# Attention in plain fp32, two heads at a time in two 64-row halves of the array, with broadcast gate rows

## What was changed

Attention leaves the fp32r format. Queries and keys are loaded once, in plain fp32, heads 0 to 3 on partitions 0 to 39 and heads 4 to 7 on partitions 64 to 103, and the scores of two heads (one in each half) are issued one after the other (SCORE). Before INTER, GpSimd scales the queries by the carried factors (CARRIED, `qc`), and INTER and the product with the values add up in the same PSUM banks, so `num` is no longer a buffer that DVE fills. The state lies in the same two halves; STATE uses 64 key columns per head instead of 40. The splits HIGH, LOW, SPLIT_HI, SPLIT_LO and the matmuls of STACK are gone, and so are the matmuls for the exponents.

The exponents are made in another way: the rows `negM` and `carry` are written to memory once, and each unit loads them back as a broadcast, `negB` over 128 partitions (512 KB) and `carB` over two times 40 (160 KB). GpSimd writes the mask into `negB` (ARGS, an AFFINE_SELECT over 128 x 1024), and ACT takes the exponential head by head with a bias (EXPS, eight instructions of 128 x 128). The product of keys and gate weights (KEYS) is on GpSimd in all stages. No fillers remain in the first stage and ahead of it; the six at each group's end stay. The data of a unit are loaded together once the unit two before is finished (`next_unit`). The slots of both tables are new and the pitch of the first stage is 2.

```diff
-HIGH, LOW = (0, 1, 2, 3), (4, 5, 6, 7)
-BESIDE = {HIGH[0]: 0, LOW[0]: 1, HIGH[1]: 1, LOW[1]: 2, HIGH[2]: 2, LOW[2]: 3, HIGH[3]: 3, LOW[3]: 4,
-          KEYS: 1, SCORE0: 3, WEIGH0: 4, INTER: 4, SCORE1: 5, STATE: 5, WEIGH1: 6, FINISH: 6,
-          SPLIT_HI: 6, SPLIT_LO: 7, TRANSPOSE: 8, STACK: 8}
-ALONE_PITCH = 3
+BESIDE = {CARRIED: 0, ARGS: 0, KEYS: 2, EXPS: 1, SCORE: 2, WEIGH: 3, INTER: 3, STATE: 4, GATE: 4,
+          VALUES: 5, FINISH: 5, TRANSPOSE: 7}
+ALONE_ORDER = (VALUES, FINISH, ARGS, EXPS, CARRIED, KEYS, SCORE, GATE, WEIGH, INTER, STATE, TRANSPOSE)
+ALONE_PITCH = 2
...
+        def load_rows(u, s):
+            sp.dma_start(negB[:, s, :], floors_d[dyn(u, 1)].to_broadcast([P, H * P])).then_inc(neg_in[s], 16)
+            for half in range(2):
+                sp.dma_start(carB[half * ROW1:half * ROW1 + D, s, :],
+                             carries_d[dyn(u, 1), half * HALF * P:(half + 1) * HALF * P].to_broadcast([D, HALF * P])
+                             ).then_inc(car_in[s], 16)
+        def next_unit(u, s):
+            sp.wait_ge(y_done, u - 1)
+            load_rows(u, s)
+            load_qk(u, s)
+            load_kvo(u, s)
...
-                mm(ARG[:, :], arg_w[:, q, :], arg_x[:, cols], start=True, stop=False)
-                mm(ARG[:, :], ident_b[:, :], mask_b[:, :].unsqueeze(1).to_broadcast([P, HALF, P]),
-                   start=False, stop=True).then_inc(arg_done, 1)
...
                 for j in range(HALF):
-                    h = half * HALF + j
-                    last = mm(SCO[:, j * P:(j + 1) * P], qk[:, s, 1, h, :], qk[:, s, 0, h, :], start=True, stop=True)
+                    cols = slice(j * P, (j + 1) * P)
+                    for half in range(2):
+                        last = mm(SCO[half][:, cols], qk[rows(half), s, 1, cols], qk[rows(half), s, 0, cols], start=True, stop=True)
...
+            if stage == INTER:
+                pe.wait_ge(qc_done, u + 1)
...
+                        last = mm(num[half][:, j * V1:(j + 1) * V1], qc[rows(half), j * P:(j + 1) * P], state[rows(half), j, :],
+                                  start=j == 0, stop=False, skip_group_check=True)
...
-                if stage in (SCORE0, SCORE1, INTER, STATE, FINISH, STACK, TRANSPOSE):
-                    keep_warm(DNB[1], 2)
-        keep_warm(DNB[1], 5)
...
+            if stage == EXPS:
+                act.wait_ge(arg_done, u + 1)
+                for half in range(2):
+                    if later:
+                        act.wait_ge(num_done, 2 * u - 1 + half)
+                    for j in range(HALF):
+                        h = half * HALF + j
+                        last = go(pT[:, half, j * P:(j + 1) * P], negB[:, s, h * P:(h + 1) * P], ACT.Exp,
+                                  bias=aT[:, dyn(u * H + h, 1)])
+                    last.then_inc(exp_done, 1)
...
+            if stage == CARRIED:
...
+                e.tensor_tensor(qc[0:SPAN, :], qk[0:SPAN, s, 0, :], carB[0:SPAN, s, :], ALU.mult).then_inc(qc_done, 1)
+            if stage == ARGS:
...
+                e.affine_select(rows, rows, [[0, H], [1, P]], ALU.is_ge, low, channel_multiplier=-1).then_inc(arg_done, 1)
```

More of the change, by code:

```diff
@@ L358, in attention @@
                 last.then_inc(sco_done, 1)
             if stage == INTER:
-                pe.wait_ge(state_new, u + 1)
-                pe.wait_ge(high_used, 4 * u + 3)
-                for h in range(H):
-                    last = mm(INT[:, h * V1:(h + 1) * V1], qk[:, s, 0, h, :], state_st[:, h * V1:(h + 1) * V1], start=True, stop=True)
+                pe.wait_ge(qc_done, u + 1)
+                if later:
+                    pe.wait_ge(state_full, u)
+                    if not alone:
+                        pe.wait_ge(num_read, u)
+                    elif q >= 2:
+                        pe.wait_ge(num_read, u - 1)
@@ new lines, in attention @@
+                for j in range(HALF):
+                    for half in range(2):
+                        h = half * HALF + j
+                        last = mm(state_bank(alone)[half * ROW1:half * ROW1 + KC, j * V1:(j + 1) * V1], kw[:, h, :],
+                                  v1[:, h * V1:(h + 1) * V1], start=True, stop=True)
+                last.then_inc(state_done, 1)
+            if stage == VALUES:
+                for half in range(2):
+                    pe.wait_ge(p_done, 2 * u + half + 1)
+                    for j in range(HALF):
+                        h = half * HALF + j
+                        last = mm(num[half][:, j * V1:(j + 1) * V1], pT[:, half, j * P:(j + 1) * P], v1[:, h * V1:(h + 1) * V1],
+                                  start=False, stop=j == HALF - 1, skip_group_check=True)
+                    last.then_inc(num_done, 1)
@@ L623, in _ @@
                 attention(uq, uq, 0, stage, uq > 0, True)
-                if stage == STATE:
+                if stage == GATE:
                     weights_hi(uq, up_in, up_hi, up_raw)
-                if stage == FINISH:
+                if stage == VALUES:
                     weights_hi(uq, dn_in, dn_hi, dn_raw)
@@ L670, in attention @@
-            if stage in (WEIGH0, WEIGH1):
-                half = int(stage == WEIGH1)
-                dve.wait_ge(exp_done, 2 * u + half + 1)
-                dve.wait_ge(sco_done, 2 * u + half + 1)
-                v.tensor_tensor(pT[:, half, :], SCO[:, :], pT[:, half, :], ALU.mult).then_inc(p_done, 1)
-            if stage == KEYS and not alone:
-                keys(dve, v, u, q, gg, later)
-            if stage == INTER:
-                dve.wait_ge(inter_done, u + 1)
-                v.tensor_tensor(num[:, :, :], INT[:, 0:H * V1].rearrange("p (h d) -> p h d", h=H),
-                                cT[:, heads].unsqueeze(2).to_broadcast([P, H, V1]), ALU.mult).then_inc(inter_read, 1)
-                if not alone:
-                    fade(v, heads)
@@ L683, in attention @@
-            if stage == STATE:
+            num = num_banks(q, alone)
+            if stage == WEIGH:
+                dve.wait_ge(sco_done, u + 1)
+                for half in range(2):
+                    dve.wait_ge(exp_done, 2 * u + half + 1)
+                    v.tensor_tensor(pT[:, half, :], SCO[half][:, :], pT[:, half, :], ALU.mult).then_inc(p_done, 1)
+            if stage == STATE:
+                dve.wait_ge(inter_done, u + 1)
+                v.tensor_tensor(state[:, :, :], state[:, :, :],
+                                decay[:, dyn(u, 1), :].rearrange("p u j -> p (u j)").unsqueeze(2).to_broadcast([P, HALF, V1]),
+                                ALU.mult).then_inc(faded, 1)
```

428 lines of the change are left out of this document (173 added, 255 removed).

## The program it belongs to

```python
def _attn_ref(q, k, v, i_gate, f_gate, o_gate):
    for t in range(S):
        m_new = np.maximum(f_gate[:, :, t] + m, i_gate[:, :, t])
        f_stab = np.exp(f_gate[:, :, t] + m - m_new)
        i_stab = np.exp(i_gate[:, :, t] - m_new)
        C = f_stab * C + i_stab * np.einsum('bhd,bhe->bhde', vt, kt)
        n = f_stab * n + i_stab * kt
        ...
        y[:, :, t] = o * h_tilde / np.maximum(np.abs(nq), 1.0)
h = x @ w_in;  g = h * (1.0 / (1.0 + np.exp(-1.702 * h)));  x2 = g @ w_out
for e in range(E):
    out += p[:, e:e + 1] * (np.maximum(x2 @ w1[e], 0.0) @ w2[e])
```

## Where the time went without the edit

| what | value |
|---|---|
| median of 3 runs | 687.5 us (687.5 to 687.73) |
| span of the profiled execution, first to last instruction | 690.6 us |
| gates and the first loads | 0 to 20.2 us |
| first stage, attention alone | 20.2 to 92.6 us |
| feed-forward groups 0 and 1, with attention | 92.6 to 181.3 and 181.3 to 269.9 us |
| feed-forward group 2, without attention | 269.9 to 342.3 us |
| experts | 342.3 to 690.6 us |
| busy share of PE, DVE, ACT, POOL | 96, 50, 28, 23% |

### Its profile

One profiled execution on the slowest core, in us unless ns is written; L12 is line 12 of the kernel. 1 busy time (PEld: TensorE's weight loads), 2 busy tenths in 40 slices (PEclk: granted clock), 3 DMA queues, 4 the chain that ended last, 5 costly groups with the idle time before them and its releaser, 6 DMA issues.

```text
span 690.6 us, 9787 instructions
## 1 busy us (share of the span) xinstructions
PE 659.7 (96%) x3700; PEld 568.0 (82%) x3700; DVE 345.4 (50%) x577; ACT 192.8 (28%) x366; POOL 158.0 (23%) x85
## 2 busy tenths in 40 slices
PE   3898999999999999988999999999999999999998
PEld 1556668889788888777989889998988988999888
DVE  4478668667686675665443333333323333333332
ACT  3344345433463442422121211112102112111110
POOL 0346424212151131365422022220222000000000
PEclk9566589999999999998999999999999999999999
DMA  6764333302532000122301101111020000000012
GB/s 153 219 192 159 76 101 87 87 0 50 128 86 60 26 0 0 47 84 84 122 1 46 39 1 47 38 47 39 1 85 1 0 1 1 1 0 1 1 39 76
DMA packets 9620, 38.45 MB, mean 56 GB/s; under 512 B 1144, under 2 KB 3416, under 8 KB 8144
## 3 DMA queue, kind: packets, MB, share of 16 engines
q1 hardware_dynamic: 9584, 37.94, 18.6%
HBM read 35.78 MB, written 2.16 MB: 55 GB/s over the span
## 4 chain that ended last, share of the span: by engine, by line
PE 89%; DVE 6%; DMA 2%; issue 1%; ACT 1%; SPq 0%; ACTq 0%; DVEq 0%
PE bank L420 12%; PE bank L421 12%; PE bank L422 12%; PE bank L411 9%; PE bank L412 9%; PE bank L413 9%; PE bank L408 5%; PE bank L409 4%; PE bank L380 4%; PE bank L398 3%; DVE g_lo L219 2%; PE bank L357 2%; PE bank L349 2%; PE bank L370 2%; PE bank L363 2%; DVE gbuf L723 1%
## 5 line engine op out<-in xcount | busy, mean ns | idle before, releaser
L420 PE MATMUL bank<-dn_hi,g_lo 128*128 128x320 f32 x576 | 181.0, 314 | 7.4 <-DVE ysum L731 6.0
L422 PE MATMUL bank<-dn_hi,g_hi 128*128 128x320 f32 x576 | 179.0, 311 | 0.0
L421 PE MATMUL bank<-dn_lo,g_hi 128*128 128x320 f32 x576 | 178.9, 311 | 0.0
L635 ACT ACTIVATE g_hi<-bank 128x512 fp32r<-128x512 f32 x96 | 57.4, 598 | 274.0 <-PE bank L413 274.0
L809 DVE SCALAR_TENSOR_TENSOR g_lo<-bank,g_hi 128x512 fp32r<-128x512 f32 x96 | 66.3, 691 | 120.3 <-ACT g_hi L635 120.0
L420 PEld LDWEIGHTS bank<-dn_hi,g_lo 128*128 128x128 f32 x576 | 109.0, 189 | 10.9 <-DVE ysum L731 6.8
L411 PE MATMUL bank<-xT,up_hi 128*128 128x512 f32 (+1 forms) x288 | 112.6, 391 | 0.0
L412 PE MATMUL bank<-xT,up_lo 128*128 128x512 f32 (+1 forms) x288 | 112.5, 391 | 0.0
L413 PE MATMUL bank<-xT,up_hi 128*128 128x512 f32 (+1 forms) x288 | 112.4, 390 | 0.0
L421 PEld LDWEIGHTS bank<-dn_lo,g_hi 128*128 128x128 f32 x576 | 108.9, 189 | 1.1
L422 PEld LDWEIGHTS bank<-dn_hi,g_hi 128*128 128x128 f32 x576 | 109.0, 189 | 0.0
(11 more groups left out here) (122 smaller groups left out, 711.1 us busy)
## 6 DMA issues: line engine op xcount, KB each, us to landing
raw<-qk_d SPq DMA_DIRECT2D x12, 960.0 KB, 7.3
up_raw<-up_d SPq DMA_DIRECT2D x12, 768.0 KB, 5.2
dn_raw<-down_d SPq DMA_DIRECT2D x12, 640.0 KB, 4.0
kvo<-kvo_d SPq DMA_DIRECT2D x12, 488.0 KB, 3.6
out_d<-acc SPq DMA_DIRECT2D x2, 640.0 KB, 3.3
out_d<-acc SPq DMA_DIRECT2D x4, 160.0 KB, 1.8
scratch_d<-split SPq DMA_DIRECT2D x1, 192.0 KB, 8.2
consts<-consts_d SPq DMA_DIRECT2D x1, 145.0 KB, 2.5
```

The costliest lines, as they stand in the source:

```text
L420: mm(dst[:, 0:DM], g_lo[:, par, f, toks], dn_hi[s][:, f, :], start=f == 0, stop=False)
L421: mm(dst[:, 0:DM], g_hi[:, par, f, toks], dn_lo[s][:, f, :], start=False, stop=False)
L422: last = mm(dst[:, 0:DM], g_hi[:, par, f, toks], dn_hi[s][:, f, :], start=False, stop=f == NF - 1)
L635: go(g_hi[:, j % 2, f, :], UPB[f][:, :], ACT.Relu).then_inc(hi2_done, 1)
```

## Measured

The edit saved 4.3% of the run time.

The changed kernel takes 660.25 us (median of 4 runs, 658.7 to 662.75), against 687.62 us (687.5 to 688.89) for the kernel before on the same chip: a ratio of 0.9574, with a 95% interval of 0.9535 to 0.9612. Run again on another chip it was 660.67 against 689.91 us, a ratio of 0.9573 (0.9553 to 0.9593). The forecast was 674.2 us. Its sign and its range were right, its size was not: 13.3 us were forecast and 27.4 came. That is the number of rival (a), "the unknown prices are low", which gave 660 and got a chance of 0.20.

The account below looks back on a forecast made before the run. TensorE with fillers was taken to bound the first stage, and TensorE at full clock the two attention groups. -14.5 (first stage) + 2.0 (clock) - 2.8 (TensorE) + 2.0 (KEYS) = -13.3 gave a median of 674.2 us, range 657 to 689.

Parts of the forecast that it names:

- rival (a): First stage and both groups: unknown prices are low (mask near 1.05, pairs side by side, early start); 660 us, chance 0.20.
- mask: GpSimd in the first stage: price not in the trace, between 1.05 and 2.3 us, taken as 1.6.
- INTER, half clock: TensorE in the first stage: 3.1 us if halves run in sequence, 1.6 if side by side; middle taken, 2.35.
- STATE, half clock: TensorE in the first stage: with 64 key columns, between 1.3 and 3.1 us, taken as 1.5.
- both remainders: GpSimd in the first stage: the two weight remainders of a block, 3.44 + 3.75 = 7.2 us per unit.
- tail after VALUES: End of the first stage: from the last product to the last `xT`, 6.0 us as before.
- TensorE in the groups: Attention's TensorE work per unit: 6.2 us before, 5.8 after; -0.35 per unit, -2.8 over eight.
- SCORE ... taken 1.5: TensorE in the groups: 0.82 us in pairs hidden behind the weights, 2.2 if not; taken 1.5.
- The border: TensorE in the groups: entering and leaving a tiling mode costs about 0.2 us, one each for SCORE and INTER, 0.4.
- The clock: Start of group 0: without fillers, 3 to 5 us of its products run at half rate, costing 2.0 us.
- Rival (d): Group 0: clock stays at half rate far into it; a stretch as long as before makes +15.3, 689.5 us; chance 0.06.
- The wait for KEYS: TensorE waits about half a microsecond for GpSimd's KEYS in units 2 and 3 of each group: +2.0 us.

Follow-up runs that it names:

- Experiment 3: The changed kernel with the two halves of a pair one after the other in SCORE, INTER and STATE, same products: 670.71 us, ratio 0.9708.
- experiment 9: The changed kernel run once more without any edit, as the measure for two combined versions: 660.67 us.

## Looking back

### Why the prediction was right, and where it was wrong

**The mechanism held.** Without fillers the first stage's chain is GpSimd, ACT and TensorE in the order given; group 0 begins at half clock; STATE waits for KEYS. Whether the halves overlap the prediction left open; they do in part.

**The step that failed is the pricing of what no row showed.** The terms of the sum were mis-sized. For INTER "I take the middle, 2.35", for STATE "I take 1.5, near the row with 40", for SCORE "taken 1.5", for the mask "I take 1.6". Every one came out below the value taken, and every one is multiplied by three to eight. For the first stage:

| term | forecast | measured | times | us |
|---|---|---|---|---|
| start of mask 0 | 14.0 | 13.15 | 1 | -0.9 |
| mask | 1.6 | 1.04 to 1.09 | 4 | -2.1 |
| CARRIED | 1.4 | 1.24 | 3 | -0.5 |
| INTER, half clock | 2.35 | 1.94 | 3 | -1.2 |
| STATE, half clock | 1.5 | 1.02 | 3 | -1.4 |
| both remainders | 7.2 | 6.2 to 6.5 | 3 | -2.3 |
| transposes | 0.63 | 0.85 | 3 | +0.7 |
| tail after VALUES | 6.0 | 5.0 | 1 | -1.0 |

Together -8.7; group 0 was 9.2 us earlier than forecast (mask 0 at 13.15 for 14.0; links of 11.7, 15.0 and 14.65 for 13.2, 17.0 and 17.0; 14.4 for 16.9 at the end). The remainders had a row of before: the earlier trace rows shows 3.75 us for `dn_lo`, which here takes 2.89 to 3.13.

**TensorE in the groups.** Forecast 5.8 us a unit, measured 4.4. The step "SCORE ... taken 1.5" is 0.4 of the 1.4, the borders ("SCORE and INTER have one each, 0.4") another 0.4, and VALUES (1.84 for 1.70), INTER (1.23 for 1.01) and STATE (0.85 for 0.60) are the rest. The 6.2 of the kernel before was 0.2 too high: from start to start its attention steps in group 1 take 5.97 us a unit, transposes left out. So TensorE gives -1.55 a unit instead of -0.35, and over eight units -12.4 instead of -2.8. Experiment 3 shows where most of it is from: in sequence the three steps cost 3.96 instead of 2.70 us.

**The border.** The 0.4 was read from L349, with the drain at a change of mode as its reason. TensorE's timeline of the kernel before does not bear it out:

```profile
119.42 0.49 PE L349 MATMUL bank<-arg_x,arg_w 24*128 24x512 f32 x1
119.84 0.39 PE L350 MATMUL bank<-mask_b,ident_b 128*128 128x512 bf16 x1
119.88 0.75 PE L357 MATMUL bank<-qk 120*128 120x128 f32 x4
...
123.08 0.48 PE L408 MATMUL bank<-xT,up_hi 128*128 x1
123.40 0.39 PE L409 MATMUL bank<-xT,up_lo 128*128 x1
```

Two products of 512 columns, L349 and L350, are 0.46 us from start to start, 0.23 each, as for products of 512 columns elsewhere. And the first product behind an attention step stands 0.32 us ahead of the next where attention uses 120 rows and no halves, against 0.34 in the changed kernel (77.11 to 77.45). What the halves add at such a border is 0.02 us here.

**The clock.** Forecast 2.0 us for group 0's cold start, measured 1.6: eight products at 0.43 instead of 0.23. In other executions and versions it was 8 to 13 products, 1.6 to 2.9 us; the changed kernel itself, run again in experiment 9, has 11 and 2.4. Rival (d) is out.

**The wait for KEYS.** Forecast 2.0 us, measured 3.4, since TensorE reaches STATE sooner than forecast: a faster TensorE lengthens the wait for GpSimd, and part of what pairs gave went there.

**Sum after the fact.** -23.7 + 1.6 - 12.4 + 3.4 + 0.4 = -30.7, against -30.4. The 0.3 stays open. The medians differ by 3 us less than the spans, since the profiled span of the kernel before was 3.1 us over its median, and that of the changed kernel is its median.

**The weighting failed too.** The prediction asked of each price on its own which value was nearest. But three of them (INTER, STATE, SCORE) hang in part on one question, whether two halves run beside each other, and for INTER and SCORE the value taken lay between yes and no. The answer was yes in part, and the three fell together. Rival (a), which put them together with a low mask and an early start, gave 660 with a chance of 0.20. That it met the median so closely is partly luck: it took the pairs at half where they cost two thirds, and its sum for the span, -27.6, is 2.8 short of the measured one. The question "do the halves overlap?" had better been a fork of the whole sum.

### What to carry to other kernels

Where several unknown prices depend on one yes-or-no question, carry both answers through the sum instead of the middle of each. Look at what an in-order engine does ahead of the next link of a chain: work that no one reads yet, as the down weights' remainder here, belongs behind it, and that one move was worth 7 us; but look at what VectorE does beside GpSimd's list then, as its instructions with two inputs in SBUF stood still for 5.0 and 8.07 us there. Fillers that lie on the chain, or that do not bring the full clock to the steps behind them, are only a cost.

### What was not expected of the hardware

The granted clock can't be read before its first change. In the changed kernel it reads 1.00 through the whole first stage, as in this stretch:

```profile
40.00:60.00 20.00, 12.29 (x101) 11.55 (x102) 7.21 (x18) 8.32 (x21) 12.23 (x8) 1.00 0.60 198
```

Yet in that stretch the products have half-rate durations: INTER takes 1.94 us at 42.12 and 1.01 at 79.16, and group 0 begins with products 0.43 us apart, later 0.23, at a clock shown as 1.00 throughout. Only the durations tell which of the two levels it is.

A granted clock below one shows up in the rest also: 0.92 over 260 to 300 us in one execution of the changed kernel and 1.00 in another, which is worth 4 us.

VectorE's multiply of 128 x 320 with two inputs in SBUF took 0.49 us alone and up to 8.07 us beside GpSimd; and the mask of 128 x 1024 took 1.09 us on GpSimd, less per column than any two-input instruction there.
